# Doubled keys and queries in DRAM, the first tile split by head pairs, reordered loads, and a written-out second iteration in a fused attention, SoLU and expert kernel

## The chip, the cores and the metric

The kernel runs on one core of a Trainium2 chip. The metric is the device time of one execution in microseconds (us), lower is better. Three runs of the kernel before gave 882.32, 883.22 and 884.14 us, with the median 883.22 us. The core has five engines with instruction streams of their own: TensorE (PE, matrix products), VectorE (DVE), ScalarE (ACT), GpSimd (POOL) and SyncE (SP), which here only starts DMA transfers. They meet through semaphores.

## The reference

Three layers follow each other over 4 batches of 768 positions, 3072 tokens in all.

```python
scores = scale * np.matmul(q, k.transpose(0, 1, 3, 2))         # 4 x 8 heads, 768 x 768, head size 64
keep = is_sink | in_window                                     # first 4 keys, and the last 128
a = softmax(np.where(keep, scores, -1e9)); x = a @ v           # (tokens, 512)
h = x @ w_in                                                   # 512 -> 1024
solu = h * softmax(h)
ln = (solu - mu) / np.sqrt(var + 1e-06) * g_ln
x2 = ln @ w_out                                                # 1024 -> 512
expert_idx = np.argmax(x2 @ w_gate, axis=1)                    # 8 experts
out[mask] = gate * (np.maximum(xe @ w1[e], 0.0) @ w2[e])       # for the tokens of each expert
```

## The kernel before, in words

The 3072 tokens are 24 tiles of 128 queries, 6 to a batch (NQ = 6). Matrix products of the weights and of queries with keys are made of two rounded halves: a value is split in a high part (a cast to fp32r) and a low part (the value less the high part), and three products hh, hl and lh are summed. So each operand costs one cast and one subtraction before TensorE may use it. For queries and keys the tile holds the 64 rows of the head size twice, in partitions 0 to 63 and 64 to 127: the queries' upper half carries the low part, and the keys come in a high tile KH and a low tile KL.

Phase one is a software pipeline over the tiles. iteration(t) does attention for tile t+1, the first SoLU product m1 (24 matmuls of 512 columns, L1331) and the layer norm for tile t, and the second product m2 (48 matmuls, L1357) for tile t-1. Every engine has its own written order of these pieces; there is no scheduler. Iterations -1 and 0 are special. In them the weights are prepared: w_in (tiles wst, cast to WIH, subtracted to WIL), w_out times the gain g_ln (tiles wso, scaled on DVE by scale_out L1037, cast on ACT by out_high L716, subtracted on POOL by out_low L520), and the router's product wprime = w_out times w_gate (L1381), which must be turned with 8 small transposes (flip_wprime L1391), scaled and split (split_wprime L1051 to L1056). wprime's columns stand behind those of w_out, so m2 gives the router's logits too. The transposed w_out for it lies in free columns of the key tiles (`parked`).

For one attention tile the steps are: split_k_high (ACT, L629), split_low (POOL, L467), split_q_high (ACT, L637), split_q_low (DVE, L1019); then for the head pairs p = 0 to 3 qk (PE, L1261 and L1262), mask_scores (DVE, L889), exps (ACT, L642), invert (DVE, L898, L906), normalise (POOL, L474, L478), flip (PE transposes, L1273), move_pt (ACT, L650), keep_prev (DVE, L914), and pv (PE, L1295, L1297). copy_sinks, flip_sinks, move_sinks and sinks carry the first four keys, which are shared. Masks are made by POOL at the start (make_mask, L415 to L435), and DVE's first mask_scores waits for mask 1 though tile 0 uses mask 0.

SP's order of transfers fixes when inputs arrive. A transfer that reuses a buffer waits on SP for the buffer, and all behind it wait too: load_v(1) waits until pv of tile 0 is through (`weighted`, 4). Phase two (from about 460 us) runs the experts; the change doesn't touch it.

Of the kernel before, what the change touches and what calls it, by code (L numbers as in the profile page):

```python
# [16 lines left out]
P = 128  # L17
# [3 lines left out]
def pipeline_kernel(nc, kT, qT, v, vsink, w_in, w_out, w_outT, g_ln, w_gate, w1, w2, out,  # L21
# [40 lines left out]
    with ctx:  # L62
# [68 lines left out]
        wso = [sb(one, "wso0", [P, F], F32)]  # L131
# [5 lines left out]
        wso.append(nc.alloc_sbuf_tensor_at("wso1", [P, F], F32, offset=raw_row0))  # L137
# [30 lines left out]

        k_in = [sem(f"k_in{i}") for i in range(2)]
# [32 lines left out]
        w_high = sem("w_high")  # L202
        w_low = sem("w_low")
        wo_in = [sem(f"wo_in{i}") for i in range(2)]
# [3 lines left out]
        wp_flip = sem("wp_flip")  # L208
        w_scaled = sem("w_scaled")
# [53 lines left out]

        def paired(a):

            return a - -(-a // NQ)
# [22 lines left out]
        def _(sp):  # L289
            def load_k(a, par):  # L290

                if a >= 2:
                    sp.wait_ge(k_low, a - 1)
                for half_ in range(2):
                    sp.dma_start(kraw[par][D * half_:D * half_ + D, :, :],
                                 kT[a:a + 1, :, :].rearrange("a d (h c) -> (a d) h c", h=H)).then_inc(k_in[par], 16)

            def load_q(a, par):

                if a >= 2:  # L300
                    sp.wait_ge(q_low, a - 1)
                for half_ in range(2):
                    sp.dma_start(qraw[par][D * half_:D * half_ + D, :, :],
                                 qT[a:a + 1, :, :].rearrange("a d (h c) -> (a d) h c", h=H)).then_inc(q_in[par], 16)
# [18 lines left out]
            load_kq(0, 0)  # L323
# [4 lines left out]
            load_kq(1, 1)  # L328
# [3 lines left out]
            def load_out(k):  # L332

                if k >= 2:

                    sp.wait_ge(wo_low, k - 1)
                sp.dma_start(wso[k % 2][:, :].rearrange("p (j n) -> p j n", j=2),
                             w_out[2 * P * k:2 * P * k + 2 * P, :].rearrange("(j p) n -> p j n", p=P)).then_inc(wo_in[k % 2], 16)

            load_out(0)  # L340
            load_out(1)
# [3 lines left out]
            load_v(1, 1)  # L345
            load_kq(2, 0)
            load_kq(3, 1)
            load_out(2)
            load_out(3)
# [51 lines left out]
        def _(pool):  # L401
# [61 lines left out]
            def split_low(a, par, i):  # L463

                pool.wait_ge(k_high, a + 1)
# [57 lines left out]
            def iteration(t, par, i, att, moe, row, ahead=None):  # L523
# [3 lines left out]
                if att:  # L527
# [6 lines left out]
                    if i is not None and not first:  # L534
                        split_low(t + 2, par, i)
# [1018 lines left out]
```

## Time and profile before

| | before |
|---|---|
| median of 3 runs | 883.22 us |
| profiled execution | 881.33 us, its span 879.7 us |
| PE busy | 819.0 us (93%) |
| DVE, ACT, POOL busy | 489.8, 439.2, 439.4 us |
| DMA | 95.60 MB, mean 109 GB/s |
| mean granted TensorE clock | 0.977 |

The span runs from the first to the last instruction, and 1.6 us of the execution lie around it. Times below count from the span's start. One slice of the page's picture is 22 us:

```profile
PE   3989999999999999999997389999999999999995
PEclk9989999999999999999999689999999999999998
DMA  9733233332233322432005393251341711634110
```

A digit is the busy share of a slice in tenths, and for PEclk the TensorE clock that was granted. The chain of waits leads back from the last instruction through whatever released each step; "idle before, releaser" says how long an engine stood and what ended it. In the windows view PE's busy share is that of the stretch, and GB/s what the DMA engines moved.

### The profile page before, as it was taken

The numbers are of one execution on the slowest core, as the hardware profiler recorded it, in microseconds if no ns is written. First come the engines' busy times: TensorE is split into PE (matmuls) and PEld (weight loads), VectorE is DVE, ScalarE is ACT, GpSimd is POOL, SyncE is SP. The second block draws the span as 40 slices with busy tenths as digits, with TensorE's granted clock in tenths as the row PEclk, the third lists the DMA queues.
The fourth block names the chain that finished last, engine by engine and source line by source line (L and its number), as shares of the span: only waits on it lengthen the run. The fifth ranks groups of instructions, "written<-read, shape, count | busy, mean of one in ns | idle before, by whom it ended". The sixth has DMA issues, their size and how long they took to land.

```text
span 879.7 us, 16899 instructions
## 1 busy us (share of the span) xinstructions
PE 819.0 (93%) x5093; PEld 689.3 (78%) x5094; DVE 489.8 (56%) x1590; ACT 439.2 (50%) x1015; POOL 439.4 (50%) x599
## 2 busy tenths in 40 slices
PE   3989999999999999999997389999999999999995
PEld 2558988889888898888986368888788888787884
DVE  3778877888778887788877532322412412345120
ACT  5636656666566665666546052432533533456221
POOL 5876776877768777687763321040040300317100
PEclk9989999999999999999999689999999999999998
DMA  9733233332233322432005393251341711634110
GB/s 275 215 83 89 73 75 106 98 98 74 73 107 100 97 73 73 107 100 71 26 26 215 118 351 117 72 193 36 112 155 39 233 37 50 218 114 138 51 36 21
DMA packets 39021, 95.60 MB, mean 109 GB/s; under 512 B 5677, under 2 KB 7725, under 8 KB 38960
## 3 DMA queue, kind: packets, MB, share of 16 engines
q1 hardware_dynamic: 30624, 74.62, 29.4%
q0 software_dynamic: 4160, 12.61, 3.7%
q10 hardware_dynamic: 4176, 7.63, 3.1%
q8 instruction: 28, 0.46, 0.2%
q14 instruction: 33, 0.27, 0.1%
HBM read 80.14 MB, written 15.76 MB: 109 GB/s over the span
## 4 chain that ended last, share of the span: by engine, by line
PE 78%; DVE 6%; ACT 4%; issue 4%; POOL 3%; DMA 2%; SPq 1%; ACTq 1%; POOLq 0%; DVEq 0%
PE XB L1357 15%; PE HB L1478 15%; PE HB L1331 14%; PE bank L1500 12%; PE bank L1504 6%; PE bank L1273 3%; PE bank L1488 3%; PE bank L1295 2%; PE bank L1297 2%; PE bank L1261 2%; PE bank L1262 2%; PE HB L1372 2%; DVE LTl L968 2%; ACT LTh L692 1%; ACT WH L722 1%
## 5 line engine op out<-in xcount | busy, mean ns | idle before, releaser
L599 POOL DMA_INDIRECT out<-yr,ids x28 | 28.3, 1010 | 225.6 <-issue 225.3
L642 ACT ACTIVATE prob<-prob,nmax 128x260 f32<-128x260 f32 (+1 forms) x192 | 93.4, 489 | 65.5 <-DVE nmax L889 65.5
L1232 DVE TENSOR_TENSOR hTl<-bank,hTh 128x512 fp32r<-128x512 f32 x56 | 38.0, 689 | 152.7 <-ACT hTh L853 149.7
L576 POOL TENSOR_TENSOR WL<-est,WH 128x1024 fp32r<-128x1024 f32 x24 | 58.5, 2464 | 71.7 <-ACT WH L722 71.7
L478 POOL TENSOR_SCALAR prob<-prob,rinv 128x132 f32<-128x132 f32 x192 | 70.0, 377 | 36.6 <-DVE rinv L906 28.7
L474 POOL TENSOR_TENSOR prob<-prob 128x256 f32<-128x256 f32 x80 | 59.1, 739 | 51.0 <-ACT prob L642 50.6
L1062 DVE TENSOR_TENSOR WL<-est,WH 128x1024 fp32r<-128x1024 f32 x40 | 50.4, 1294 | 50.8 <-ACT WH L722 50.7
L848 ACT ACTIVATE hbuf<-HB 128x512 f32<-128x512 f32 x56 | 33.4, 596 | 85.1 <-PE HB L1478 85.1
L889 DVE CUSTOM_DVE_ANT_0 prob<-bank,mask 128x260 f32<-128x260 f32 (+1 forms) x192 | 70.0, 401 | 6.9 <-PE bank L1262 4.0
L722 ACT CAST WH<-est 128x1024 fp32r<-128x1024 f32 x64 | 63.2, 1046 | 21.3 <-issue 19.9
L866 ACT ACTIVATE yr<-bank,gates 128x512 f32 x28 | 19.3, 688 | 103.7 <-PE bank L1504 103.7
L1261 PE MATMUL bank<-KH,qs 128*128 128x260 f32 (+1 forms) x192 | 55.8, 311 | 14.0 <-POOL mask L415 10.5
L1500 PE MATMUL bank<-WH,hTh 128*128 128x512 f32 x224 | 64.3, 409 | 0.0
L1478 PE MATMUL HB<-WH,x2h 128*128 128x512 f32 x224 | 62.3, 400 | 1.6 <-DVE x2l L1215 1.6
L467 POOL TENSOR_TENSOR KL<-kraw,KH 128x1056 fp32r<-128x1056 f32 x24 | 60.3, 2514 | 4.7 <-ACT KH L629 4.0
L1478 PE MATMUL HB<-WL,x2h 128*128 128x512 f32 x224 | 62.2, 400 | 0.0
L1500 PE MATMUL bank<-WL,hTh 128*128 128x512 f32 x224 | 62.0, 399 | 0.0
L1478 PE MATMUL HB<-WH,x2l 128*128 128x512 f32 x224 | 61.8, 398 | 0.0
L1331 PE MATMUL HB<-WIH,xTh 128*128 128x512 f32 x192 | 55.4, 411 | 6.0 <-DVE LTl L968 5.8
L1357 PE MATMUL XB<-WOL,LTh 128*128 128x260 f32 x384 | 60.2, 290 | 0.0
L1019 DVE TENSOR_TENSOR qs<-qraw,qs 64x1024 fp32r<-64x1024 f32 x24 | 31.6, 1318 | 46.3 <-POOL ubuf L507 38.0
L1504 PE MATMUL bank<-WH,hTl 128*128 128x512 f32 x224 | 56.9, 396 | 0.5 <-DVE hTl L1232 0.5
(167 smaller groups left out, 2075.7 us busy)
## 6 DMA issues: line engine op xcount, KB each, us to landing
est<-w SPq DMA_DIRECT2D x64, 512.0 KB, 5.1
kraw<-kT SPq DMA_DIRECT2D x48, 264.0 KB, 4.1
qraw<-qT SPq DMA_DIRECT2D x48, 256.0 KB, 5.1
xs<-routed ACTq DMA_DIRECT2D x29, 257.0 KB, 2.8
vt<-v SPq DMA_DIRECT2D x24, 256.0 KB, 2.6
routed<-padrow SPq DMA_DIRECT2D x8, 257.0 KB, 3.8
wst<-w_in SPq DMA_DIRECT2D x4, 512.0 KB, 6.9
wso<-w_out SPq DMA_DIRECT2D x4, 512.0 KB, 6.8
```

Source lines behind the costliest of these rows:

```text
L467: pool.tensor_tensor(KL[:, :, cols], kraw[par][:, :, :], KH[:, :, cols], ALU.subtract).then_inc(k_low, 1)
L474: pool.tensor_tensor(prob[:, both, P + NS:WIN], prob[:, both, P + NS:WIN], prob[:, both, 0:P], ALU.add).then_inc(merged, 1)
L478: pool.tensor_scalar(prob[:, h, P:WIN], prob[:, h, P:WIN], rinv[:, h:h + 1], 1.0, ALU.mult, ALU.mult).then_inc(normed, 1)
L642: act.activation(prob[:, h, scored(a)], prob[:, h, scored(a)], ACT.Exp, bias=nmax[:, h:h + 1], scale=-1.0, accum_out=esum[:, h, 0:1]).then ...
L722: act.copy(WH[par][:, c, :], est[c][:, :]).then_inc(ew_high, 1)
L889: dve.tensor_tensor_reduce(out=prob[:, h, scored(a)], in0=S[h % 2][:, scored(a)], in1=mask[:, min(i, NMASK - 1), scored(a)], scale=-SCALE, ...
L1261: pe.matmul(S[h % 2][:, scored(a)], qs[par][:, h, :], KH[:, h, window_of(i)], start=True, stop=False)
L1331: op = pe.matmul(HB[:, n * DM:n * DM + DM], x[:, P * c:P * c + P], w[:, c, n * DM:n * DM + DM], start=(k, c) == ("hh", 0), stop=(k, c) == ...
L1357: op = pe.matmul(XB[:, n, 0:XH], x[:, P * c:P * c + P], w[:, c, n * XH:n * XH + XH], start=(k, c) == ("hh", 0), stop=(k, c) == ("lh", FC - 1))
L1478: op = pe.matmul(HB[:, n * DM:n * DM + DM], x[:, P * c:P * c + P], w[par][:, c, n * DM:n * DM + DM], start=(k, c) == ("hh", 0), stop=(k, c ...
L1500: pe.matmul(OT[:, :], hTh[:, P * f:P * f + P], w[:, DC + f // 2, (f % 2) * DM:(f % 2) * DM + DM], start=(j == 0 and k == "hh" and c == 0), ...
L1504: op = pe.matmul(OT[:, :], hTl[:, P * f:P * f + P], WH[par][:, DC + f // 2, (f % 2) * DM:(f % 2) * DM + DM], start=False, stop=(f == FC - 1))
```

## The change

The host gives kT and qT with their 64 rows twice, so that one transfer fills 128 partitions where there were two of 64. Tile 0 is loaded in two halves of four heads, and cast and subtracted by head pairs. The loads are reordered; all four w_out tiles have their own buffer. scale_out goes: ACT scales while it casts, and DVE makes the low part with one operation on scaled data. wprime is computed the other way round (w_outT as the stationary operand, w_gate's 8 columns moving), so the transposes go. The casts of w_in are 3 on ACT and 1 on POOL. Iterations -1 and 0 are now written out, with another order on each engine. Iteration 1 and all later ones keep their order but for out_high(3) and out_low(3), which move into iteration 1, and for flip_wprime and split_wprime, which leave it.

```diff
@@ SP @@
-                for half_ in range(2):
-                    sp.dma_start(kraw[par][D * half_:D * half_ + D, :, :],
+                sp.dma_start(kraw[par][:, :, :],
                                  kT[a:a + 1, :, :].rearrange("a d (h c) -> (a d) h c", h=H)).then_inc(k_in[par], 16)
...
+            def load_first(i):
+                heads = slice(i * H // 2, (i + 1) * H // 2)
+                sp.dma_start(kraw[0][:, heads, :], ...
+                sp.dma_start(qraw[0][:, heads, :], ...
@@ POOL @@
-            def out_low(k):
...
+            def in_high(c):
+                pool.wait_ge(wst_in[c], 16)
+                pool.tensor_copy(WIH[:, c, :], wst[c][:, :]).then_inc(w_last, 1)
...
             make_mask(0)
+            split_low(0, 0, 0, slice(0, 2))
+            split_low(0, 0, 0, slice(2, 4))
             make_mask(1)
-            split_low(0, 0, 0)
+            split_low(0, 0, 0, slice(4, 6))
+            normalise(0, 0)
+            split_low(0, 0, 0, slice(6, 8))
...
+            normalise(1, 3)
+            copy_sinks(1)
             make_routing()
+            norm_solu(0)
@@ ACT @@
+            def split_first_high(p):
+                act.wait_ge(first_in[p // 2], 32)
+                heads = slice(2 * p, 2 * p + 2)
+                act.copy(KH[:, heads, 0:STEP], kraw[0][:, heads, :]).then_inc(k_high, 1)
+                act.copy(qs[0][:, heads, :], qraw[0][:, heads, :]).then_inc(q_high, 1)
...
             def out_high(k):
-                act.wait_ge(w_scaled, 2 * k + 2)
-                act.copy(WOH[:, 2 * k:2 * k + 2, 0:DM], wso[k % 2][:, :].rearrange("p (j n) -> p j n", j=2)).then_inc(wo_high, 1)
+                act.wait_ge(wo_in[k], 16)
+                if k == 0:
+                    act.wait_ge(small_in, 32)
+                for j in range(2):
+                    f = 2 * k + j
+                    act.activation(WOH[:, f, 0:DM], wso[k][:, j * DM:j * DM + DM], ACT.Copy,
+                                   scale=gcol[:, f:f + 1]).then_inc(wo_high, 1)
@@ DVE @@
+            def out_low(k):
+                dve.wait_ge(wo_high, 2 * k + 2)
                 for j in range(2):
                     f = 2 * k + j
-                    dve.tensor_scalar(wso[k % 2][:, j * DM:j * DM + DM], wso[k % 2][:, j * DM:j * DM + DM],
-                                      gcol[:, f:f + 1], None, ALU.mult).then_inc(w_scaled, 1)
+                    dve.scalar_tensor_tensor(WOL[:, f, 0:DM], wso[k][:, j * DM:j * DM + DM], gcol[:, f:f + 1],
+                                             WOH[:, f, 0:DM], ALU.mult, ALU.subtract).then_inc(wo_low, 1)
@@ PE @@
-            def wprime(r):
...
-                for c in range(DC):
-                    op = pe.matmul(XB[0:E, r // 2, (r % 2) * (F // 4):(r % 2) * (F // 4) + F // 4], wg[:, c, :],
-                                   parked[:, 4 * c + r, SPARE:SPARE + F // 4],
+            def wprime(first, end):
+                if first == 0:
+                    pe.wait_ge(small_in, 32)
+                    pe.wait_ge(wot_in, 16 * DC)
+                for f in range(first, end):
+                    r, at = f // 2, SPARE + (f % 2) * P
+                    for c in range(DC):
+                        op = pe.matmul(XB[:, 0, f * E:f * E + E], parked[:, 4 * c + r, at:at + P], wg[:, c, :],
+                                       start=(c == 0), stop=(c == DC - 1))
...
+            qk(1, 3, 1, 1)
+            wprime(0, FC)
+            flip(1, 1)
```

SP, in the kernel before, from the first transfer of the second tile's keys on: wso is w_out, parked the transposed w_out, vt the values.

```order
L295 DMA kraw<-kT 64x1056 x2
L303 DMA qraw<-qT 64x1024 x2
L329 DMA gcol<-g_ln 128x8
L330 DMA wg<-w_gate 128x4x8
L337 DMA wso<-w_out 128x2x512
L337 DMA wso_54<-w_out 128x2x512
L344 DMA parked<-w_outT 128x4x256 x4
L314 DMA vt<-v 128x512
```

The same place in the changed kernel, from the last of w_in on:

```order
L345 DMA wst_53<-w_in 128x1024
L331 DMA vsraw<-vsink 32x512 x3
L347 DMA gcol<-g_ln 128x8
L348 DMA wg<-w_gate 128x4x8
L324 DMA vt<-v 128x512
L306 DMA kraw<-kT 128x1056
L313 DMA qraw<-qT 128x1024
L353 DMA wso<-w_out 128x2x512 x3
L353 DMA wso_54<-w_out 128x2x512
L357 DMA parked<-w_outT 128x4x256 x4
```

The second tile's keys and queries have gone ahead of v and w_in (they stand before this piece), and the waiting transfer vt (load_v(1)) now stands ahead of all of w_out and its transpose instead of behind the half of them.

PE in iteration 0 of the kernel before, from the first transposes to the sinks: XB<-parked,wg is wprime.

```order
L1381 MATMUL XB<-parked,wg 8x256 x4
L1273 MATMUL bank<-ident,prob 128x128 x4
L1261 MATMUL bank<-KH,qs 128x260
L1262 MATMUL bank<-KL,qs 128x260
L1261 MATMUL bank<-KH,qs 128x260
L1262 MATMUL bank<-KL,qs 128x260
L1381 MATMUL XB<-parked,wg 8x256 x8
L1273 MATMUL bank<-ident,prob 128x128 x4
L1381 MATMUL XB<-parked,wg 8x256 x4
L1304 MATMUL bank<-ident,sinkp 128x128
```

The same place in the changed kernel:

```order
L1329 MATMUL bank<-ident,prob 128x128 x4
L1317 MATMUL bank<-KH,qs 128x260
L1318 MATMUL bank<-KL,qs 128x260
L1317 MATMUL bank<-KH,qs 128x260
L1318 MATMUL bank<-KL,qs 128x260
L1441 MATMUL XB<-wg,parked 128x8 x32
L1329 MATMUL bank<-ident,prob 128x128 x4
L1360 MATMUL bank<-ident,sinkp 128x128
```

wprime is 32 matmuls with 128 stationary and 8 moving columns instead of 16 with 8 and 256, all in one piece ahead of the second transposes.

DVE at the end of iteration 0 of the kernel before (WOH, WOL and wso are w_out, LTl the low part of the normed SoLU's first half):

```order
L914 TENSOR_TENSOR pts<-bank,below 128x512
L1037 TENSOR_SCALAR wso<-wso,gcol 128x512 x2
L1019 TENSOR_TENSOR qs<-qraw,qs 64x1024
L1037 TENSOR_SCALAR wso_54<-wso_54,gcol 128x512 x2
L1045 COPY padrow<-XB 8x512 x2
L968 TENSOR_TENSOR LTl<-HB,LTh 128x512
```

The same place in the changed kernel:

```order
L948 TENSOR_TENSOR pts<-bank,below 128x512
L1053 TENSOR_TENSOR qs<-qraw,qs 64x1024
L1080 SCALAR_TENSOR_TENSOR WOL<-wso,gcol,WOH 128x512 x2
L1087 TENSOR_SCALAR wpf<-XB,gcol 128x8 x8
L1090 CAST WOH<-wpf 128x8x8
L1092 TENSOR_TENSOR WOL<-wpf,WOH 128x8x8
L1002 TENSOR_TENSOR LTl<-HB,LTh 128x512
```

Two scalings and the copy of wprime have left, and one low part of w_out and the splitting of wprime stand ahead of LTl.

## Rows read from the trace of the kernel before

**Rows 1.** Windows by iteration: stretch, length, PE, PEld, DVE, ACT, POOL busy, PEclk, DMA, GB/s.

```profile
26.36:56.61 30.25, 24.14 (x126) 14.44 (x126) 22.50 (x53) 14.32 (x32) 24.60 (x30) 0.94 0.58 149
56.61:79.53 22.92, 20.65 (x149) 17.71 (x150) 17.05 (x52) 11.51 (x30) 17.04 (x24) 0.93 0.27 68
79.53:97.62 18.09, 17.94 (x143) 16.21 (x144) 14.42 (x57) 11.26 (x32) 11.37 (x22) 1.00 0.25 61
```

**Rows 2.** Chain of waits, up to iteration 1: start, us, what.

```profile
20.60 1.24 POOL sinkp L495
...
38.62 2.39 POOL WOL L520
...
48.06 1.97 POOL ubuf L507 x2
...
51.31 2.88 DVE wso L1037 x2
...
56.61 4.58 PE HB L1331 x12
61.20 0.35 PE XB L1391 x8
...
62.81 1.09 DVE wpf L1051 x8
...
75.19 2.40 POOL KL L467
```

**Rows 3.** Timeline of the start: start, us, engine line op out<-in xcount [idle before].

```profile
2.94 0.28 POOL L415 TENSOR_SCALAR_AFFINE_SELECT mask<-mask 128x128 bf16<-128x128 bf16 x1
...
4.16 0.23 POOL L431 TENSOR_SCALAR mask<-mask 128x4 bf16<-128x4 bf16 x1
...
5.73 1.07 ACT L629 CAST KH<-kraw 128x1056 fp32r<-128x1056 f32 x1 [3.60 <-DMA kraw<-kT]
...
6.89 2.41 POOL L467 TENSOR_TENSOR KL<-kraw,KH 128x1056 fp32r<-128x1056 f32 x1 [2.50 <-ACT KH L629]
...
11.35 0.30 DVE L889 CUSTOM_DVE_ANT_0 prob<-bank,mask 128x132 f32<-128x132 f32 x1 [0.97 <-POOL mask L422]
...
24.31 0.35 SPq L314 DMA_DIRECT2D vt<-v  x1
```

**Rows 4.** Windows of the DMA engines (GB/s is the last column).

```profile
4.00:8.00 4.00, 0.00 (x0) 0.00 (x0) 0.00 (x0) 1.08 (x2) 1.41 (x3) 1.00 1.02 246
8.00:12.00 4.00, 1.39 (x6) 1.23 (x6) 1.92 (x5) 1.28 (x2) 3.61 (x7) 1.00 1.03 421
...
20.00:27.00 7.00, 5.81 (x29) 4.51 (x30) 5.80 (x4) 4.64 (x7) 6.86 (x12) 1.00 1.08 371
```

**Rows 5.** Timeline of PE, matmuls near to the new wprime in shape.

```profile
24.20 1.12 PE L1311 MATMUL bank<-sinkpT,vs 128*128 128x128 f32 x4
...
46.66 3.55 PE L1381 MATMUL XB<-parked,wg 128*8 128x256 f32 x8
...
86.16 0.64 PE L1273 MATMUL bank<-ident,prob 128*128 128x128 f32 x4
86.55 0.37 PE L1261 MATMUL bank<-KH,qs 128*128 128x260 f32 x1
```

**Rows 6.** Windows of PE alone: length, busy, PEclk, DMA, GB/s.

```profile
44.00:46.00 2.00, 0.43 (x2) 1.00 0.05 18
48.00:50.00 2.00, 2.00 (x6) 0.50 0.04 14
```

**Rows 7.** Timeline of DVE, operations of the kinds that stand ahead of m1.

```profile
50.06 1.22 DVE L1019 TENSOR_TENSOR qs<-qraw,qs 64x1024 fp32r<-64x1024 f32 x1 [0.67 <-POOL ubuf L507]
...
55.78 0.69 DVE L968 TENSOR_TENSOR LTl<-HB,LTh 128x512 fp32r<-128x512 f32 x1 [0.29 <-ACT LTh L692]
...
64.64 0.68 DVE L931 TENSOR_REDUCE lnst<-HB 128x1 f32<-128x512 f32 x1
...
75.22 3.44 DVE L1019 TENSOR_TENSOR qs<-qraw,qs 64x1024 fp32r<-64x1024 f32 x1 [1.76 <-POOL ubuf L507]
```

More of the change, by code:

```diff
@@ L130, in pipeline_kernel @@
         wpf = sb(one, "wpf", [P, FC, E], F32)
-        wso = [sb(one, "wso0", [P, F], F32)]
+        wso = [sb(one, f"wso{i}", [P, F], F32) for i in range(FC // 2 - 1)]
         SPARE = 4 * STEP
@@ L166, in pipeline_kernel @@
         XB = ctx.enter_context(nc.psum_tensor("XB", [P, 2, 512], F32))
+        first_in = [sem(f"first_in{i}") for i in range(2)]
         k_in = [sem(f"k_in{i}") for i in range(2)]
@@ L202, in pipeline_kernel @@
         w_high = sem("w_high")
+        w_last = sem("w_last")
         w_low = sem("w_low")
-        wo_in = [sem(f"wo_in{i}") for i in range(2)]
+        wo_in = [sem(f"wo_in{i}") for i in range(FC // 2)]
         wo_high = sem("wo_high")
@@ L724, in iteration @@
             def iteration(t, par, i, att, moe, row, ahead=None):
-                first = t == -1
-                second = t == 0
                 last = t == NT - 1
@@ L750, in iteration @@
                         sink_high(t + 1)
-                    if first:
-                        split_k_high(t + 2, par, i)
-                    if second:
-                        out_high(1)
                 if last:
@@ L1064, in iteration @@
             def iteration(t, par, i, att, moe, row, before):
-                first = t == -1
-                second = t == 0
                 last = t == NT - 1
@@ L1098, in iteration @@
                     solu_max(t)
+                if t == 1:
+                    out_low(3)
                 if att:
@@ L1412, in iteration @@
                     rank(t - 2)
-                if second:
-                    wprime(0)
                 if att:
@@ L1417, in iteration @@
                     qk(a, 3, par, i)
-                if second:
-                    wprime(1)
-                    wprime(2)
                 if x2:
@@ L1424, in iteration @@
                     flip(a, 1)
-                if second:
-                    wprime(3)
                 if x2:
@@ L1440, in iteration @@
                     qk(a + 1, 0, 1 - par, (i + 1) % NQ)
+            qk(0, 0, 0, 0)
+            qk(0, 1, 0, 0)
+            qk(0, 2, 0, 0)
             pe.wait_ge(pool_const, 4)
-            qk(0, 0, 0, 0)
-            iteration(-1, True, False, False, False, 0)
-            pe.wait_ge(w_high, DC)
-            iteration(0, True, True, False, False, 1)
+            flip(0, 0)
+            qk(0, 3, 0, 0)
+            flip(0, 1)
+            flip_sinks(0)
+            pv(0, 0, 0)
+            pv(0, 1, 0)
+            qk(1, 0, 1, 1)
+            pv(0, 2, 0)
+            pv(0, 3, 0)
+            sinks(0)
+            pe.wait_ge(w_high, DC - 1)
+            pe.wait_ge(w_last, 1)
+            m1(0, 0, 8)
+            qk(1, 1, 1, 1)
+            m1(0, 8, 16)
+            qk(1, 2, 1, 1)
+            m1(0, 16, 24)
+            flip(1, 0)
+            qk(1, 3, 1, 1)
+            wprime(0, FC)
+            flip(1, 1)
+            flip_sinks(1)
+            for p in range(HP):
+                pv(1, p, 1)
+            sinks(1)
+            flip_solu(0, 0)
+            flip_solu(0, 1)
+            qk(2, 0, 0, 2)
             iteration(1, True, True, True, False, 2)
```

266 lines of the change are left out of this document (145 added, 121 removed).

## The prediction, made before the changed kernel had run

> **What bounds the kernel now.** I read the page first. PE is busy for 93% of the span, so almost everywhere only work taken off PE could save time, and this change takes off little. The picture in 40 slices has its weak places at the start, at the turn to the experts and at the end. The change touches only the first of these, so I went to the windows by iteration. The third row [rows 1] is the steady state: one iteration from one m1 to the next takes 18.09 us with PE busy for 17.94. Nothing that the change does to later tiles (one transfer in place of two, on a queue and with data that nobody waits for there) can be seen through that. The first two rows [rows 1] are the place: iteration 0 takes 30.25 us and iteration 1 takes 22.92, and ahead of them stand 26.36 us of start. Against the steady pace there are 26.4 + 12.2 + 4.8 us to be had. Whatever comes out of them reaches the end whole, because behind them is one chain at PE's pace.
>
> Then the chain of waits. In iteration 0 it runs over POOL's low part of w_out (2.39 us a piece, inside the attention of tile 1), the norm of the SoLU (1.97) and DVE's scaling of w_out (2.88, directly before LTl and m1) [rows 2]. In iteration 1 it runs over 12 matmuls of m1 in 4.58 us, 8 transposes of wprime, wpf on DVE, and POOL's KL for tile 4 [rows 2]. The timeline of the start shows keys landing at 5.73, KL in one piece of 2.41 us, and the first masked scores at 11.35 [rows 3].
>
> **The start, up to m1 of tile 0.** Of the first transfers 246 GB/s are moved while they have 64 partitions each, and 421 GB/s while w_in comes with 128 [rows 4]. The first half (0.53 MB) should be there about 0.8 us sooner than the keys now, at 4.9. A head pair is a quarter of the work: 0.3 us a cast (from 1.07), 0.6 us for KL (from 2.41) [rows 3]. So the first pair could be multiplied at 6. But DVE waits for mask 1, and this mask (1.45 us, from 2.94 to 4.39 [rows 3]) is now made behind two KL pieces: 5.2 + 2 x 0.6 + 1.45, and 0.6 for DVE's and POOL's subtractions standing in each other's way, gives 8.4. The first masked scores come at 8.4 in place of 11.35, 2.95 us earlier. The four rounds of a pair follow as before, with ACT's casts between them as before (KH and qs of tile 1). The subtraction of the sinks took 1.24 us next to DVE's work [rows 2]; it is a 128x32 operation and should take 0.3 now that DVE's long one isn't beside it, 0.9 less. m1 of tile 0 then starts about 3.5 us earlier, at 22.8: the sum would give 3.85, and the cast of x is no longer covered by a qk piece. The other engines have their w_in parts by then, one cast being POOL's.
>
> **Iteration 0.** Here one wait decides, and it is new. SP stands at load_v(1) until pv of tile 0 is through. Before, the transfer was issued at 24.31 [rows 3]; now 2.95 + 0.9 us earlier and one qk piece (1.0) later, at 21.5. Before, half of w_out and its whole transpose were already on their way then; now all of it is behind. Behind the wait are v (0.26 MB), keys and queries of tile 2 (1.06), w_out (2.1) and its transpose (2.1). The first 1.32 MB at 421 GB/s take 3.1 us, the other 4.2 MB at 371 GB/s [rows 4] take 11.3. With 1.3 us from issue to the first byte and 1.4 from the last byte to the waiting engine (keys of tile 0: 0.54 MB at 246 GB/s after a first byte at about 2.2 would end at 4.4, used at 5.73 [rows 3]) the transpose is usable at 21.5 + 1.3 + 14.4 + 1.4 = 38.6. PE has nothing left to do from about 33 on, since wprime stands in one piece ahead of the second transposes of tile 1, and behind it wait flip, the copy, keep_prev, all of pv and m1.
>
> Then wprime itself, w. It is 32 matmuls, which the trace counts as 64 (the 16 of before as 32). The trace has no such shape, so both ends. Low: the 8 small transposes took 0.35 us, 44 ns each [rows 2], 2.8 us in all. High: four matmuls of the sinks, 128 stationary columns, took 1.12 us or 0.28 each [rows 5], 17.9 in all. Between them four transposes with 128 and 128 columns took 0.39, 0.1 each [rows 5], 6.2. The clock matters: after two microseconds in which PE was busy for 0.43, the granted clock fell to 0.50, the 1.2 GHz level, and wprime's last part ran at 0.44 us a matmul [rows 5, 6]. The same will happen in the 5 us of standing, so I take the small transposes at half the clock, 88 ns, and a little for the wider array: w = 6.
>
> The Trainium skill, "TensorE: Matmul & The Clock Gate", section "LDWEIGHTS (loading the stationary operand)", gives columns / 1.2 in ns for a weight load, whatever the rows in use, 107 ns for 128 columns. The 44 ns of the small transposes [rows 2], which load 128 columns from 8 rows, speak against it as a floor. By it w would be 6.8 as an estimate, and m1 0.8 us later.
>
> Behind w on the way to m1: transposes 0.5, copy 0.6, keep_prev 0.6, queries' low part 1.22, out_low(1) 1.3 (two of the 0.69 kind), the split of wprime 1.9 (62.73 to 64.64), LTl 0.7 [rows 2, 7], and some 0.6 for hand-overs: 7.5. So m1 of tile 1 starts at 38.6 + 6 + 7.5 = 52.1 in place of 56.61, 4.5 us earlier. The other chain, POOL's, is done before: 50.0 less 3.5 for the start and 4.8 for two pieces of w_out [rows 2], plus about 3 for the masks and routing work that moved behind, is 44.7. It covers nothing of w but would take over below w = 0.
>
> **Iteration 1.** Gone from the chain: 0.35 us of transposes and 1.9 of splitting [rows 2, 7]. New: out_low(2) on DVE (1.3) ahead of the first mask, mostly beside m1's first 12 matmuls; out_high(3) on ACT (1.2) ahead of the second pair's exponentials; out_low(3) on DVE (1.3) between the maxima and the last scores, on the chain. I book 22.4 for 22.92, bounds 20.4 (the clock is up: 12 matmuls in 3.0 rather than 4.58 [rows 2], and one of the two hides) and 24. The collision at the end stays: queries' low part 3.44 us in place of 1.22, next to KL [rows 2, 7], since both still wait for the same event.
>
> On this the Trainium skill, "SBUF — State Buffer", term "shared port pair", says that the loser of DVE and GpSimd is blocked for a whole instruction. The 3.44 us agree (1.22 plus most of 2.40). By the rule each of the eight new DVE pieces of w_out could hold POOL for 0.7 us, an estimated 1.4 more in iteration 0 if two of them meet POOL's chain.
>
> **Sum.** 4.5 + 0.5 = 5.0 us. The profiled execution has 881.33 (879.7 of span and 1.6 around it), so 876.3. That execution lies 1.9 below the median of the runs, 883.22; a median should come between 876.3 and 878.2, and I say 877.0.
>
> **Rivals.** (A) w is small, 2.8 us, and the clock stays up: 8.2 us in all, 873.8. For it: 44 ns [rows 2]. Against: the standing before. (B) iteration 1 shrinks to 20.5 as well, or w_out comes faster than 371 GB/s: 2 us more off the forecast's sum, or off A's, 872 to 875. For it: 421 GB/s [rows 4]. (C) The other side: wprime's matmuls with a full 128x128 stationary operand cost what the loading costs, at the low clock, 0.22 us or more each (twice the 0.1 of the transposes, still under the 0.28 of the sinks [rows 5]). w is 14.1, m1 starts at 60.2, and the kernel is 3.1 slower: 884.4, by the median some 886. It decides from 0.18 us a matmul (w = 11.0) on. For it: the low clock [rows 6] and the sinks' row; against it: nothing but the small transposes. (D) w between 9 and 12, no change to be told. (E) The transfers of 128 partitions go no faster than those of 64, so the doubling doesn't do what it should: 2.1 MB of keys and queries before w_in at 246 GB/s come 3.6 us later than I reckoned. w_in is then just late for m1 of tile 0, and the start's gain falls to about 2: 878.5. Against it: 421 GB/s for w_in from the same queue [rows 4].
>
> **Chances.** Forecast 0.42; A 0.17; B 0.15; C 0.12; D 0.09; E 0.05. A measurement of this kernel can tell 0.2%, 1.8 us. Faster by more: the forecast, A, B, E and a little of D, 0.79. Within: most of D, 0.09. Slower: C, 0.12. The range takes in A, most of B, and C up to its lower price: 871 to 884.5.
>
> **What would show it.** First masked scores at about 8.4; m1 of tile 0 at 22.8; load_v(1) on SP at 21.5; PE idle from 33 to about 38.6 with the DMA engines busy, ended by the transpose of w_out; 64 wprime records in 6 us at the low clock; m1 of tile 1 at 52, of tile 2 at 74.5; from there on 18.1 us an iteration. Wrong it would be if PE didn't stand before wprime, if wprime took over 11 us, if iteration 1 grew, or if a steady iteration moved by over 0.1 us, which times 21 would outweigh a third of the sum.

## The result, and the profile after

The changed kernel takes 890.1 us, the median of 4 runs (888.6 to 891.04), beside 883.68 of the kernel before on the same chip (882.32 to 885.8). The ratio is 1.0077, 95% interval 1.0058 to 1.0097: 0.8% slower, where 877.0 and "faster" were forecast. The profiled execution has 890.61 us, a span of 888.7 and a mean granted clock of 0.962.

The windows by iteration show where it was lost. First the columns, as in [rows 1], then from m1 of tile 0 to m1 of tile 1, from there to m1 of tile 2, and one steady iteration:

```profile
core 0: us, PE busy (x) PEld busy (x) DVE busy (x) ACT busy (x) POOL busy (x), PEclk, DMA share, GB/s
25.02:62.63 37.61, 30.04 (x157) 27.64 (x158) 17.48 (x51) 13.08 (x30) 16.98 (x38) 0.64 0.51 178
62.63:86.48 23.85, 20.64 (x141) 17.85 (x142) 18.99 (x46) 12.75 (x32) 16.30 (x22) 0.93 0.21 72
86.48:104.57 18.09, 17.93 (x144) 16.22 (x144) 14.60 (x57) 11.16 (x32) 12.28 (x21) 1.00 0.22 74
```

Against [rows 1] the start is 1.3 us shorter, iteration 0 is 7.4 longer, iteration 1 is 0.9 longer, and a steady iteration is the same to 0.01. Most of iteration 0 now runs at a low clock: 0.64 on average for 0.94. Its piece around wprime, cut at PE's standing, at wprime and at m1 of tile 1:

```profile
34.20:41.20 7.00, 0.01 (x1) 0.02 (x1) 6.57 (x19) 4.99 (x12) 6.16 (x21) 0.66 1.08 378
41.20:54.86 13.66, 13.65 (x65) 13.66 (x65) 0.00 (x0) 0.00 (x0) 2.11 (x4) 0.50 0.06 22
54.86:62.63 7.77, 7.20 (x54) 6.35 (x55) 5.66 (x16) 3.44 (x7) 0.00 (x0) 0.65 0.24 57
```

In the first row PE does nothing and the DMA engines are full. In the second DVE and ACT do nothing at all and PE is busy, at half the clock. PE's timeline says what with, and where m1 of tile 1 comes (start us, us, line, operation; in brackets the idle time before it and what ended it):

```profile
33.93 0.28 PE L1318 MATMUL bank<-KL,qs 128*128 128x260 f32 x1
41.21 13.79 PE L1441 MATMUL XB<-wg,parked 128*128 128x8 f32 x64 [7.00 <-DMA parked<-w_outT]
54.86 1.09 PE L1329 MATMUL bank<-ident,prob 128*128 128x128 f32 x4
...
56.10 0.70 PE L1351 MATMUL bank<-pts,vt 128*64 128x128 f32 x4
...
62.63 1.16 PE L1387 MATMUL HB<-WIH,xTh 128*128 128x512 f32 x4 [0.57 <-DVE LTl L1002]
```

wprime is the second row: 64 records in 13.65 us, 0.213 each. The chain of waits, which in [rows 2] ran through POOL and DVE here, now has the transfer of the transposed w_out and this one block, one behind the other:

```profile
30.86 10.21 DMA parked<-w_outT
41.21 13.79 PE XB L1441 x64
```

The start (compare [rows 3]): the first masked scores, SP's waiting transfer, the cast of x and m1 of tile 0.

```profile
8.56 0.30 DVE L923 CUSTOM_DVE_ANT_0 prob<-bank,mask 128x132 f32<-128x132 f32 x1 [1.35 <-POOL mask L440]
...
16.02 1.22 DVE L1053 TENSOR_TENSOR qs<-qraw,qs 64x1024 fp32r<-64x1024 f32 x1
16.16 1.69 POOL L487 TENSOR_SCALAR prob<-prob,rinv 128x132 f32<-128x132 f32 x2 [1.12 <-DVE rinv L940]
...
20.77 2.16 DVE L1073 TENSOR_TENSOR WIL<-wst,WIH 128x1024 fp32r<-128x1024 f32 x1 [0.66 <-ACT WIH L727]
...
22.79 0.34 SPq L324 DMA_DIRECT2D vt<-v  x1
23.31 0.51 ACT L658 ACTIVATE prob<-prob,nmax 128x260 f32<-128x260 f32 x1 [1.63 <-DVE nmax L923]
...
24.31 0.56 ACT L689 CAST xTh<-bank 128x512 fp32r<-128x512 f32 x1
...
25.02 1.17 PE L1387 MATMUL HB<-WIH,xTh 128*128 128x512 f32 x4 [1.65 <-ACT xTh L689]
```

### The profile page after: what moved, and what is told of

Its sections match the earlier page's. It is cut to its first block, busy times and chain, and to the rows that moved or that the text cites. A ratio compares the mean times of both kernels' runs of the same rounds, so it can differ in the third digit from the quotient of the medians.

```text
span 888.7 us, 16917 instructions
## 1 busy us (share of the span) xinstructions
PE 825.6 (93%) x5117; PEld 702.9 (79%) x5118; DVE 490.4 (55%) x1591; ACT 439.9 (49%) x1024; POOL 432.9 (49%) x600
## 4 chain that ended last, share of the span: by engine, by line
PE 81%; DVE 4%; ACT 4%; DMA 3%; issue 3%; SPq 2%; POOL 2%; ACTq 1%; DVEq 0%; POOLq 0%
PE XB L1415 15%; PE HB L1547 14%; PE HB L1387 14%; PE bank L1569 12%; PE bank L1573 6%; PE bank L1329 3%; PE bank L1353 3%; PE bank L1557 3%; PE bank L1351 3%; PE bank L1317 2%; PE bank L1318 2%; PE HB L1430 2%; DMA est<-w 2%; PE XB L1441 2%; DVE LTl L1002 1%
## 5 line engine op out<-in xcount | busy, mean ns | idle before, releaser
L487 POOL TENSOR_SCALAR prob<-prob,rinv 128x132 f32<-128x132 f32 x192 | 74.1, 398 | 33.1 <-DVE rinv L940 25.2
L476 POOL TENSOR_TENSOR KL<-kraw,KH 128x1056 fp32r<-128x1056 f32 (+2 forms) x28 | 61.3, 2189 | 3.0 <-ACT KH L652 2.3
L1415 PE MATMUL XB<-WOH,LTh 128*128 128x260 f32 x384 | 55.8, 289 | 1.4 <-DVE LTl L1002 1.4
```

The lines of the kernel that those rows point to most:

```text
L476: pool.tensor_tensor(KL[:, heads, cols], kraw[par][:, heads, :], KH[:, heads, cols], ALU.subtract).then_inc(k_low, 1)
L487: pool.tensor_scalar(prob[:, h, P:WIN], prob[:, h, P:WIN], rinv[:, h:h + 1], 1.0, ALU.mult, ALU.mult).then_inc(normed, 1)
L1415: op = pe.matmul(XB[:, n, 0:XH], x[:, P * c:P * c + P], w[:, c, n * XH:n * XH + XH], start=(k, c) == ("hh", 0), stop=(k, c) == ("lh", FC - 1))
```

## The experiments

Thirteen kernels ran, in four groups (their labels count from e1 to e13), each group beside the kernel before on its own chip; only the ratios compare across groups. Two marks are followed in every trace: the start of m1 of tile 1 (before 56.61, after 62.63), and wprime.

| run | median us | before, us | ratio [95%] | m1(1) | wprime |
|---|---|---|---|---|---|
| changed kernel | 890.1 | 883.68 | 1.0077 [1.0058, 1.0097] | 62.63 | 13.79 |
| e1_wout_first | 878.56 | 882.09 | 0.9948 [0.9931, 0.9965] | 51.66 | 9.90 |
| e2_keep_warm | 886.0 (one run) | 882.09 | - | 60.42 | 11.25 |
| e3_double_only | 880.15 | 882.09 | 0.9974 [0.9958, 0.9990] | 54.89 | old form |
| e4_two_pieces | 879.45 | 882.09 | 0.9971 [0.9953, 0.9989] | 50.73 | 6.3 + 2.7 |
| e5_spread | 882.99 | 881.51 | 1.0016 [1.0006, 1.0026] | 58.76 | 8 pieces |
| e6_low_moved | 882.86 | 881.51 | 1.0010 [0.9999, 1.0021] | 57.87 | 8 pieces |
| e8_x_first | 882.25 | 881.51 | 1.0009 [0.9997, 1.0021] | 56.49 | 8 pieces |
| e7_shapes | 892.77 (one run) | 881.51 | - | 68.15 | doubled |
| e9_keys_later | 880.31 | 881.65 | 0.9980 [0.9967, 0.9994] | 52.39 | 9.46 |
| e10_gap_filled | 877.96 (one run) | 881.65 | - | 54.39 | 8 pieces |
| e11_together | 878.32 | 881.65 | 0.9956 [0.9941, 0.9971] | 52.23 | 8 pieces |
| e12_wide_first | 874.7 | 881.32 | 0.9925 [0.9902, 0.9948] | 50.19 | 7.31 |
| e13_wide_after | 883.21 | 881.32 | 1.0015 [0.9998, 1.0033] | 59.12 | 9.44 |

### Is it the standing, or wprime? (e1, e2)

e1 is the changed kernel with the waiting transfer behind w_out and its transpose:

```diff
-            load_v(1, 1)
-            load_kq(2, 0)
             for k in range(FC // 2): ...   # w_out
             for c in range(DC): ...        # w_outT
+            load_v(1, 1)
+            load_kq(2, 0)
```

> The changed kernel with one edit in the order of the loads: load_v(1) and the keys and queries of tile 2, which wait for pv of tile 0, stand behind all of w_out and its transpose. Theory S (standing and clock): what lost the time is that PE stood 7.0 us (34.2 to 41.2) for the transpose of w_out and that wprime then ran at half the clock. The transpose should now be there before 28; PE doesn't stand, the granted clock stays at 1.00, the 64 records take 6.8 us in place of 13.7 (0.107 each for 0.213), m1 of tile 1 starts at 34.2 + 6.8 + 7.8 = 48.8 in place of 62.6, and the execution takes about 877. Rival F (form): loading 128 stationary columns of f32 costs 0.21 us at any clock; wprime still takes 13.7, m1 of tile 1 starts at 55.6, and the execution takes about 883.5. Rival O (order): the written-out order of iteration 0 is what costs; m1 of tile 1 doesn't come before 60, and the execution stays over 888.

PE did not stand, m1 of tile 1 came 11.0 us sooner than in the changed kernel, and the kernel is 0.5% faster than before. Yet wprime took 9.90 and not the expected 6.8, since the clock fell inside it (PE alone; the second column is PE's busy time, then the granted clock):

```profile
33.00:36.00 3.00, 2.89 (x25) 1.00 0.08 22
36.00:39.00 3.00, 3.00 (x27) 0.92 0.00 0
39.00:42.00 3.00, 3.00 (x15) 0.50 0.00 0
42.00:45.00 3.00, 3.00 (x15) 0.50 0.00 0
```

27 records in 3 us almost wholly at the high clock, 15 at the low one: 0.11 and 0.20 us each. So two effects add up in the changed kernel: 7 us of standing, and records that cost over twice what the forecast had for them (0.213 us in place of 0.094).

e2 leaves the loads as they are and keeps PE at work while it waits:

```diff
+            for _i in range(30):
+                pe.matmul(XB[:, 1, 0:512], xTh[:, 0:P], WIH[:, 0, 0:DM], start=True, stop=True)
             wprime(0, FC)
```

> The changed kernel with 30 matmuls of 512 columns (6.4 us at the full clock) into an unused half of XB, in front of wprime, while PE waits for the transpose of w_out anyway; their result is overwritten later. Only PE's clock should differ. Theory S: the clock is at 1.00 when wprime starts at about 41.2, its records take 0.107 us each or 6.8 in all, unless the small matmuls themselves let the clock fall again after some us; the execution is 6 to 7 us shorter than the changed kernel's 890. Rival F: 13.7 us again, 890.

PE's timeline of e2, the added matmuls and wprime:

```profile
34.87 6.97 PE L1509 MATMUL XB<-WIH,xTh 128*128 128x512 f32 x30
41.68 11.25 PE L1441 MATMUL XB<-wg,parked 128*128 128x8 f32 x64
```

Its windows of PE alone:

```profile
41.00:44.00 3.00, 3.00 (x26) 1.00 0.33 133
44.00:47.00 3.00, 3.00 (x17) 0.55 0.00 0
```

wprime began at the full clock and lost it on its own within 3 us. That the low clock is only a heritage of the standing is refuted; the standing costs 2.5 us of wprime (13.79 less 11.25). The one run took 886.0 us, 4 less than the changed kernel where 6 to 7 were expected.

### The doubling alone (e3)

The kernel before, with keys and queries twice in DRAM and one transfer for two:

```diff
-                for half_ in range(2):
-                    sp.dma_start(kraw[par][D * half_:D * half_ + D, :, :], ...
+                sp.dma_start(kraw[par][:, :, :], ...
```

> The kernel before with one part of the change alone: keys and queries twice in DRAM, one transfer of 128 partitions in place of two of 64. Theory S: queries of tile 0 are there some 1.5 us sooner than 7.99, the first scores 1 us sooner or not at all, since POOL's KL and masks lead to them; steady iterations stay at 18.09 us; the execution takes 0 to 1.5 us less than the kernel before. Rival D (the doubling costs): the transfers read the same bytes as before, but if they come in the way of others a steady iteration or the turn to the experts grows; more than 1 us slower.

The window of 4 to 8 us, and the first masked scores:

```profile
4.00:8.00 4.00, 0.00 (x0) 0.00 (x0) 1.34 (x1) 2.12 (x2) 2.77 (x4) 1.00 1.01 366
9.97 0.29 DVE L887 CUSTOM_DVE_ANT_0 prob<-bank,mask 128x132 f32<-128x132 f32 x1 [0.97 <-POOL mask L420]
```

Between 4 and 8 us the engines moved 366 GB/s in place of 246 [rows 4], KH's cast came at 4.36 for 5.73 [rows 3], the first masked scores at 9.97 for 11.35, m1 of tile 1 at 54.89 for 56.61. This part of the change is worth 0.3%, and the forecast's rival E (no use in it) is refuted.

### Splitting and spreading wprime (e4, e5, e6, e8)

e4 is e1 with five of the eight groups of wprime where they were and three behind the transposes of the SoLU; DVE's split of wprime and out_low(2) go into iteration 1:

```diff
-            wprime(0, FC)
+            wprime(0, 5)
             flip(1, 1)
...
             flip_solu(0, 1)
+            wprime(5, FC)
```

> The kernel of the first run (w_out and its transpose ahead of the waiting loads), and wprime in two pieces, 20 matmuls ahead of the second transposes of tile 1 and 12 behind the transposes of the SoLU; on DVE the splitting of wprime and out_low(2) move from in front of m1 of tile 1 into iteration 1, behind its second mask_scores. Theory S: the transposes start at 38.5 rather than 41, and LTl has out_low(1) alone ahead of it; the second piece covers the way over LTh and LTl; m1 of tile 1 starts at 46 to 47 and tile 2's about 22.5 later, 1.5 to 2.5 us under the first run, about 875. Rival O: 888 or more. If the splitting in iteration 1 only moves the cost, the run equals the first, 877.

The first 40 records took 6.31 us, the last 24 2.74, 0.114 each. m1 of tile 1 came 0.9 us sooner than in e1, but that did not reach the time: the intervals of the two ratios overlap. The mark is loose too: m1 of tile 0, up to which the two kernels compute alike, stands at 24.71 in e1 and at 25.83 in e4.

e5 is e1 with the eight groups one by one, from the last quarter of m1 of tile 0 to the last pair of pv of tile 1. e6 is e5 with out_low(2) and out_low(3) moved to places of iteration 1 where DVE waited. e8 is e6 with ACT's cast of x of tile 0 ahead of exps(1, 0).

```diff
+            m1(0, 16, 20); wprime(0, 1); m1(0, 20, 24); wprime(1, 2)
             flip(1, 0)
+            wprime(2, 3); qk(1, 3, 1, 1); wprime(3, 4)
             flip(1, 1)
             flip_sinks(1)
             for p in range(HP):
+                wprime(4 + p, 5 + p)
                 pv(1, p, 1)
```

> The kernel with w_out and its transpose loaded first (878.56 us, m1 of tile 1 at 51.66), and in it the eight groups of wprime (8 records each) one by one between m1 of tile 0, the transposes and the pairs of pv of tile 1. Theory S (the loads of 128 columns cost 0.107 us a record at the full clock, and it was 8-column matmuls in one long row that let the clock fall to 0.50): the groups take 0.86 us each (6.9 in all for 9.90), the granted clock stays at 1.00 from 30 to 48 us, pv's pairs take 0.44 a row for 0.70, PE is ready about 5 us sooner, but POOL's SoLU and then DVE's row (queries' low part, WOL, the split of wprime, LTl) end at about 48.5, so m1 of tile 1 starts at 48.9 and the kernel takes 875.9. Rival K (the clock falls at this place whatever stands between, for example because of the transposes): records stay at 0.15 to 0.21, m1 of tile 1 at 51 to 52, time 878 to 879. Rival D (DVE or POOL already sets the end of iteration 0 in that kernel): clock up, but m1 of tile 1 still at 51.5 and PE standing over 2 us ahead of it.

Neither theory, and the most telling of the misses: m1 of tile 1 came 7 us later than in e1. PE's timeline:

```profile
37.51 0.96 PE L1441 MATMUL XB<-wg,parked 128*128 128x8 f32 x8
...
42.68 1.12 PE L1329 MATMUL bank<-ident,prob 128*128 128x128 f32 x4 [2.84 <-DVE pts L948]
...
46.65 1.88 PE L1441 MATMUL XB<-wg,parked 128*128 128x8 f32 x8
48.45 0.70 PE L1351 MATMUL bank<-pts,vt 128*64 128x128 f32 x4
```

Between matmuls of 512 columns the groups took 0.96 us and the clock stayed at 1.00. But with wprime no longer ahead of the second transposes PE reached them too early and stood 2.84 us for DVE. Behind that the clock was at 0.50 up to m1 at 58.76, some 15 us in which groups take 1.88 and rows of pv 0.70. Moving work out of the block opened a hole that the block had filled.

> As the spread kernel, and DVE's out_low(2) stands behind the first half_max of iteration 1, out_low(3) behind the third inversion, where DVE waited 1.47 and 0.90 us. Theory (iteration 1 is 23.7 to 23.9 in place of 22.9 because out_low(2), 2.2 us beside POOL's subtraction of v, stands ahead of the first masked scores, and out_low(3) runs into POOL's normalising, 1.80 for 0.72, on which PE's transposes wait 1.67 and 1.10): iteration 1 takes 21.3 to 22, the kernel 2 us less than the spread kernel, about 874. Rival (iteration 1 is held by POOL's KL of 2.4 us between the normalisings and the low clock after it, wherever out_low stands): iteration 1 takes 23.5 again and the two kernels are equal.

Iteration 1 took 23.73 us (57.87 to 81.60), as the rival had it, and the two times are equal. In e5 itself it had taken 22.82 and not the 23.7 to 23.9 that the theory set out from, so moving out_low did not shorten it. e8, with the same moves, has 23.07.

> As the kernel with out_low moved, and ACT's cast of x of tile 0 ahead of the exponentials of the first round of tile 1. Theory (m1 of tile 0 started at 25.0 and not 22.8 since this cast waited behind exponentials whose scores stood behind DVE's 2.16 us low part of w_in): m1 of tile 0 starts when POOL's part of w_in is there, at about 23.7 for 24.7, m1 of tile 1 up to 1 us sooner, 0.5 to 1 us less in all. Rival (w_in's low parts on DVE or the exponentials now come late): m1 starts sooner but its WIL matmuls wait, and m1 of tile 1 stays.

m1 of tile 0 started at 24.10 for 25.63, m1 of tile 1 at 56.49 for 57.87. The two runs with the cast first, e8 and e11, have this mark at 24.10 and 24.34, the eleven kernels with the old order and this start at 24.59 to 26.07. So the cast behind the exponentials held m1 of tile 0, by 0.3 to 2 us; one pair of traces can't size it better, as this mark scatters by over 1 us between kernels with the same start. Of the time 0.6 us went, less than these runs can tell.

### What sets a record's time (e7)

e5 with an extra group ahead of each of wprime's: even ones with 32 moving columns for 8, odd ones with 64 stationary columns for 128.

```diff
+                        if f % 2 == 0: pe.matmul(XB[:, 0, f * E:f * E + DC * E], parked[..., at:at + P], wg[:, :, :], ...
+                        else: pe.matmul(XB[0:P // 2, 0, f * E:f * E + E], parked[..., at:at + P // 2], wg[:, c, :], ...
```

> As the spread kernel, with an extra group of 8 records ahead of each of the eight of wprime (its sums are overwritten by the group behind it): the four even ones with 32 moving columns in place of 8, the four odd ones with 64 stationary columns in place of 128. Theory S (the record costs the load of its stationary columns): 32 moving columns take the same 0.107 us a record at the full clock, 64 stationary ones about 0.054; the time rises by 4 x 0.86 + 4 x 0.43 = 5.1 us where PE is the bound, less where DVE is. Rival (a fixed cost of each record of 0.1 us, or one by the moving columns): 64 stationary columns take 0.107 too, or the 32 moving ones take more, 0.12 or above.

PE's timeline of e7 (L1442 has 32 moving columns, L1445 64 stationary ones, L1448 is wprime itself):

```profile
39.17 1.76 PE L1442 MATMUL XB<-wg,parked 128*128 128x32 f32 x8
40.74 1.85 PE L1448 MATMUL XB<-wg,parked 128*128 128x8 f32 x8
42.45 0.57 PE L1317 MATMUL bank<-KH,qs 128*128 128x260 f32 x1
...
52.70 0.97 PE L1445 MATMUL XB<-wg,parked 128*64 128x8 f32 x8
53.59 1.88 PE L1448 MATMUL XB<-wg,parked 128*128 128x8 f32 x8
```

From start to start, all at the low clock: eight records with 32 moving columns 1.57 us, with 8 moving columns 1.71, with 64 stationary columns 0.89. Four times the moving columns cost nothing, half the stationary ones halve the time. The time of these records goes by their stationary columns.

This holds for few moving columns only. The old wprime, in the kernel before, has 8 stationary and 256 moving columns, and at the granted clock 1.00 its 16 records took 0.226 us each, which no count of stationary columns explains:

```profile
39.45 3.62 PE L1381 MATMUL XB<-parked,wg 128*8 128x256 f32 x16
```

### Iteration 1, and filling the hole (e9, e10, e11)

e9 is e1 with POOL's KL of tile 3 behind the second normalising, out_low(2) behind the first half_max, and PE's wait for WOL taken piece by piece:

```diff
-                    if i is not None: split_low(t + 2, par, i)
                     normalise(t + 1, 1)
+                    if i is not None: split_low(t + 2, par, i)
```

> The kernel with w_out and its transpose loaded first (878.56 us against 882.09 of before on its chip, ratio 0.9948; iteration 1 23.74), and in iteration 1: POOL's KL of tile 3 behind the second normalising instead of ahead of it, DVE's out_low(2) behind the first half_max instead of ahead of the first masked scores, and PE's wait for WOL taken piece by piece. Theory (iteration 1 is held by POOL's 2.45 us between the two normalisings, on which the transposes wait 1.67 and 1.10, by out_low(2) ahead of the scores, and by the low clock that follows the standing: 1.94 and 1.37 for 1.12): no standing before the scores of the fourth pair, iteration 1 takes 20 to 21, ratio to before 0.991 (874 to 875 beside 882). Rival (PE then comes to WOL, to the third normalising or to v before they are ready, and stands there): iteration 1 22.5 to 23.7, ratio 0.994 to 0.995.

The rival: iteration 1 took 23.51. The waits for POOL's prob shrank from 1.67 and 1.10 to 0.41, and others opened: 0.50 and 0.75 for WOL and 2.14 at its end. out_low(3) next to KL took 3.53 us for its usual 1.4. The kernel is slower than e1, too (0.9980 to 0.9948, and the intervals don't overlap).

e10 is e5 with 13 matmuls of 512 columns ahead of flip(1, 1), that is in the hole.

> The spread kernel with 13 matmuls of 512 moving columns, whose results nobody reads, in the 2.84 us in which PE stood ahead of the transposes of the second pairs of tile 1. Theory (it was this standing that let the clock fall, and the small matmuls behind it, pv and the pieces of wprime, that kept it down from 43 to 58 us): the clock stays at 1.00, the pieces take 0.9 in place of 1.8, pv's rows 0.44 in place of 0.68, and m1 of tile 1 starts at 51.5 to 52.5 in place of 58.76, 6 to 7 us sooner. Rival (the clock falls among pv and 8-column pieces whatever came before): the clock is down by 48 us and m1 of tile 1 starts at 55 to 58.

m1 of tile 1 came at 54.39, 4.4 us sooner than in e5 and not 6 to 7. Three of the last four groups took 0.96 to 1.06 us in place of 1.8, so it had been the standing that threw the clock down. From 48 us on it fell again, among pv and the groups (0.67 in 48 to 51, 0.50 in 51 to 54), as the rival had it. Both were half right.

```profile
48.00:51.00 3.00, 3.00 (x25) 0.67 0.03 5
51.00:54.00 3.00, 3.00 (x15) 0.50 0.63 232
```

e11 is e9 with the cast of x first, four groups spread and four in the hole, each behind one matmul of 512 columns.

> The kernel with KL of tile 3 later, and in it ACT's cast of x of tile 0 first, four of the groups of wprime one by one (between the pieces of m1 of tile 0, the transposes and the scores), the other four in the wait ahead of the second transposes of tile 1, each behind one matmul of 512 moving columns that nobody reads. Theory (with the wait filled and with wider matmuls between the groups the clock holds): all groups 0.86 to 0.95 us, pv at the full clock, m1 of tile 1 at 49 to 50 in place of 51.66, ratio to before 0.988 to 0.990. Rival (one wide matmul between groups is too little, the clock falls in them): the last groups at 1.8, pv at 0.69 a row, m1 of tile 1 at 53 to 56, ratio 0.995 or above.

The rival again: one wide matmul between two groups did not hold the clock (0.50 from 39 to 48 us, groups at 1.71). The ratio is no better than e1's.

### The moving columns alone (e12, e13)

The same 64 records with the same stationary operands, each with the 8 moving columns repeated 16 times; what the copies leave beside the eight columns that count is overwritten by the next group or read by nobody. e12 is this in e1, e13 in the changed kernel.

```diff
-                        op = pe.matmul(XB[:, 0, f * E:f * E + E], parked[:, 4 * c + r, at:at + P], wg[:, c, :],
+                        op = pe.matmul(XB[:, 0, f * E:f * E + 16 * E].rearrange("p (n e) -> p n e", e=E),
+                                       parked[:, 4 * c + r, at:at + P], wg[:, None, c, :].to_broadcast([P, 16, E]),
```

> The kernel with w_out and its transpose loaded first (878.56 beside 882.09, ratio 0.9948; wprime 9.90, m1 of tile 1 at 51.66), with the moving operand of each of wprime's matmuls repeated 16 times: 128 moving columns for 8, the same stationary 128 columns, the same 64 records in one piece. Theory (a record costs the load of its stationary columns, and it is the few moving columns that let the clock fall): at the full clock the record stays at 0.11 us, the clock stays at 1.00 from 34 to 49 us, wprime takes 7.0 to 7.5, pv's rows 0.44 for 0.69, m1 of tile 1 starts at 49, 2.5 sooner, ratio 0.992. Rival (the clock falls for another reason, or 128 moving columns add their own time to the load): wprime takes over 9.9, up to 14, m1 of tile 1 at 51.5 to 56, ratio 0.995 to 1.0.

PE's timeline of e12, from wprime to m1 of tile 1:

```profile
34.83 7.31 PE L1441 MATMUL XB<-wg,parked 128*128 128x128 f32 x64
44.04 0.45 PE L1351 MATMUL bank<-pts,vt 128*64 128x128 f32 x4 [0.29 <-DVE pts L948]
...
50.19 2.05 PE L1387 MATMUL HB<-WIH,xTh 128*128 128x512 f32 x4 [1.43 <-DVE LTl L1002]
```

Windows of PE alone in wprime:

```profile
36.00:39.00 3.00, 3.00 (x29) 1.00 0.00 0
39.00:42.00 3.00, 3.00 (x30) 1.00 0.00 0
```

Sixteen times the moving columns made wprime 2.5 us shorter: 0.114 us a record, the clock at 1.00 to its end and through pv. m1 of tile 1 started at 50.19, 1.2 later than expected, as DVE's row to LTl now ends last (1.43 of standing): beside POOL's work its low part of w_out took 1.82 us for 1.41 in e1, and the cast of wprime 0.98 for 0.19. This version, 874.7 us with a ratio of 0.9925 [0.9902, 0.9948], is the fastest of all that ran.

> The changed kernel as it is (890.1 us, wprime 13.79 at clock 0.50 behind 7.00 us of standing, m1 of tile 1 at 62.63), with the same 128 moving columns for 8. Theory (the standing brings the clock down, the few columns keep it there): the clock rises again inside wprime, which takes 8.5 to 11; pv's rows go at the full clock; m1 of tile 1 at 57 to 60, the time 3 to 5 us shorter than the changed kernel, ratio to before 1.002 to 1.004. Rival (the clock stays at 0.50 in it): wprime 13.8 or more, ratio 1.0077 or above.

PE's timeline of e13:

```profile
41.87 9.44 PE L1441 MATMUL XB<-wg,parked 128*128 128x128 f32 x64 [6.75 <-DMA parked<-w_outT]
```

Windows of PE alone in wprime, e13:

```profile
42.00:45.00 3.00, 3.00 (x15) 0.50 0.28 107
45.00:48.00 3.00, 3.00 (x23) 0.80 0.00 0
48.00:51.00 3.00, 3.00 (x29) 1.00 0.00 0
```

Behind the same standing the clock is at 0.50 at first, but now it comes back inside wprime, which takes 9.44 and not 13.79. This one edit, with every wait of the changed kernel left in, brings its ratio from 1.0077 to 1.0015.

## Why the prediction was wrong, step by step

- **First masked scores**: 8.4 forecast, 8.56 measured. Right; e3 shows the doubling's share of it.
- **m1 of tile 0**: 22.8 forecast, 25.02 measured. The sum left out three things, and e8 tests the last of them: POOL's normalising beside DVE's low part of the queries (1.69 us, elsewhere 0.72), DVE's low part of w_in at 2.16 us and the scores behind it, and ACT's exponentials ahead of the cast of x. With the cast first the mark came at 24.10 and 24.34 (e8, e11), so the last is real, while its size and the shares of the other two stay open: kernels with this same start have 24.59 to 26.07.
- **load_v(1)**: 21.5 forecast, 22.79 measured. From there to PE's first record 18.4 us, forecast 17.1. The rate in the standing was as forecast (378 GB/s for 371); earlier it was not: from 24.3 to 26 us 377 GB/s and from 26 to 30 us 315 to 323, where the sum had 421 for the first part.
- **Standing**: 5.6 us forecast, 7.00 measured, and ended by what the prediction named.
- **w, the step that failed**: 6 us forecast, 13.65 measured; rival C (14.1, chance .12) had its mechanism and its number. The prediction priced a record with the small transposes, 44 ns, doubled them for the low clock and added a little. These load 128 columns too, but of 8 rows; as a price of a load of 128 by 128 they were too low by a factor of over 2, and no run shows whether the rows or the kind of operation make the difference. The nearer row was already in [rows 5]: transposes of 128 and 128 columns at 0.1 us, at the full clock. Doubled for the low clock, which the prediction itself foresaw, they give 12.5. The sum behind the forecast used this row undoubled, as a figure "between" its bounds; only rival C doubled it. The high bound, 0.28 us from the sinks [rows 5], is no price of a matmul either: the same four records take 0.65 us in all at 52.76 us of the same trace. The low clock was rightly foreseen for wprime, but from the standing alone; that wprime itself would bring it down and keep it there was not (e2, e13).
- **Behind w**: 7.5 us forecast, 7.77 measured. Right.
- **m1 of tile 1**: 52.1 forecast, 62.63 measured. The 10.5 us are 2.6 of the later transfer, 7.65 of w and 0.3 behind it.
- **Iteration 1**: 22.4 forecast, 23.85 measured. DVE's out_low(2) took 2.44 us beside POOL's subtraction of v (1.73), out_low(3) stood beside a normalising of 1.80, and PE waited 1.67 and 1.09 for POOL. e6 and e9 moved these and gained nothing: when one goes, the next wait takes its place. With iteration 1 written as in the changed kernel, its length is 23.74 in e1, 22.98 in e2, 22.82 in e5, 22.50 in e12 and 22.51 in e13, so 1.3 us of it change without any move in it. What exactly sets it between 22.5 and 23.9 stays open.
- **Steady iterations**: 18.1 forecast, 18.09 measured, as before.
- **The end**: m1 of tile 2 is 6.95 us later than before, but the span is 9.0 longer. From the first expert's matmul to the end of the span the changed kernel takes 375.3, the kernel before 373.4, e3 376.1, e4 373.6 and e8 373.2, though the change touches nothing there. So the remaining 2 us are within the scatter between executions; the medians differ by 6.4 (890.1 less 883.68), which is what m1 of tile 2 says.

Would the forecast have held with w right? No: with 13.65 its own sum gives m1 of tile 1 at 59.8 and a kernel 2.6 us slower. And with w of 6 in the measured kernel m1 of tile 1 would have been at 55.0 and m1 of tile 2 at 78.8, 0.7 sooner than before: no change to be told. w decided the sign, and the smaller errors in the waits had used up nearly all of the gain beside it.

The Trainium skill, "TensorE: Matmul & The Clock Gate", section "LDWEIGHTS (loading the stationary operand)", gives columns / 1.2 in ns. At the full clock the records of 128 by 128 agree: 107 ns by the page, 0.11 us measured. At the granted clock 0.50 they don't: 0.213 us, twice the figure, so the measurement decides, and the 6.8 us that the prediction worked out from the page for a stretch at the low clock should have been 13.7. The small transposes don't agree with the page either: 128 columns, from 8 rows, in 44 ns at the full clock.

The Trainium skill, "SBUF — State Buffer", section "Terms", on the "shared port pair": the loser of DVE and GpSimd is blocked for a whole instruction. The rows agree in kind: beside work of the other engine POOL's normalising took 1.80 us for 0.72, and DVE's low part of w_out 3.53 for 1.4 (e9).

## What to carry to other kernels

Price a matmul with few moving columns by its stationary columns and by the clock that it will find, and look for the row with the same stationary shape, rows and columns both, not for the shortest one. If a rival differs from the sum only in such a price, take the nearer row for the sum. Before a block of such matmuls, ask whether PE stands ahead of it: here standing and narrow matmuls together put the next 15 us and more at half the clock, pv's rows too (0.69 us for 0.44). Up to 128 moving columns under the same load were free here and gave the clock back; and before a block is split up, ask which wait it had covered.

## What was not expected of the hardware

- A record with a stationary operand of 128 by 128 took 0.10 to 0.11 us at the full clock and 0.20 to 0.21 at the half one, with 8, 32 or 128 moving columns alike (0.114 with 128 at the full clock); with 64 stationary columns 0.11 at the half clock (0.89 us for eight). With 8 stationary and 256 moving columns it took 0.226 at the full clock, so the moving columns count again somewhere between.
- PE busy without a gap did not keep the clock: with 8 moving columns it fell from 1.00 to 0.50 inside wprime though PE had not stood since m1 of tile 0, ten us before (e1), or had just done 30 matmuls of 512 columns (e2). With 128 moving columns it stayed (e12), and it rose again behind a standing of 6.75 us (e13).
- A standing of 2.84 us, followed by transposes, pv and narrow groups, was followed by 15 us at 0.50 (e5).
- Keys and queries in transfers of 128 partitions came at 366 GB/s in the stretch where those of 64 had 246 (e3).
